# Attention's tasks in another order on each engine, in a fused attention and two-MLP kernel

### What is the reference?

```python
scores = scale * np.matmul(q, k.transpose(0, 1, 3, 2))
keep = (pos[None, :] < n_sink) | ((rel >= 0) & (rel < window))      # 4 sinks, window 128
scores = np.where(keep, scores, -1e9); scores = scores - scores.max(-1, keepdims=True)
a = np.exp(scores); a = a / (a.sum(-1, keepdims=True) + 1e-09)
attn_out = np.matmul(a, v)
h = x @ w_in;  g = P(h) / (Q(h) + 1e-6);          x = g @ w_out      # first MLP
h = x @ w_in2; g = h * (1 / (1 + exp(-1.702*h))); out = g @ w_out2   # second MLP
```

### What was edited?

It moves tasks in the lists and computes the same. V is split two steps later (n = 3). The q and k pieces are transposed and their high parts made at n = 3, 5 and 1 in place of 2, 5 and 0, and VectorE's low parts come one step after ScalarE's high parts (n = 4, 0, 2). Values go from 6 to 7 steps behind the scores. X's two high parts come at n = 5 and, in the next unit, n = 0, its low parts at n = 0 and 1. TensorE transposes probabilities before the q and k piece, GpSimd splits v before it normalises, and some orders inside a step change. What no longer fits in the loop (one block of values, a high part and two low parts of X) stands behind it. TensorE has one added wait, for the sinks' low part.

```diff
-    V_AT, X_AT = 1, NQ - 2
-    QK_AT = (2, 5, 0)
+    V_AT, X_AT = 3, NQ - 1
+    QK_AT = (3, 5, 1)
...
 # GpSimd
+                    if n in (V_AT + 1, V_AT + 2):
+                        v_low(u, n - V_AT - 1)
                     if u or n:
                         normalise(*divmod(NQ * u + n - 1, NQ))
-                    if n in (V_AT + 1, V_AT + 2):
-                        v_low(u, n - V_AT - 1)
...
 # TensorE
+                if c == 1:
+                    pe.wait_ge(qk_sink, u + 1)
...
-                    scores(u, n)
                     if u == 0 and n == 0:
                         transpose_qk(0, 1)
+                    scores(u, n)
+                    if gs >= T_LAG:
+                        transpose_probs(*divmod(gs - T_LAG, NQ))
                     if n == QK_AT[2]:
                         transpose_qk(u, 2)
-                    if gs >= T_LAG:
-                        transpose_probs(*divmod(gs - T_LAG, NQ))
+                    if gs > NQ:
+                        values(*divmod(gs - NQ - 1, NQ))
                     if n in QK_AT[0:2] and u + 1 < UNITS:
                         transpose_qk(u + 1, QK_AT.index(n))
-                    if u:
-                        values(u - 1, n)
...
+            values(u - 1, NQ - 1)
             values(u, 0)
...
 # ScalarE
+                    if u in W_UNITS and n == 3:
+                        w_high(W_UNITS.index(u))
...
                     exps(u, n)
+                    if n == X_AT and u:
+                        act.wait_ge(o_ready, 2 * u - 1)
+                        x_high(u - 1, *X_PARTS[0])
...
-                    if n >= X_AT and u:
-                        act.wait_ge(o_ready, 2 * (u - 1) + n - X_AT + 1)
-                        x_high(u - 1, *X_PARTS[n - X_AT])
+                    if n == 0 and u >= 2:
+                        act.wait_ge(o_ready, 2 * u - 2)
+                        x_high(u - 2, *X_PARTS[1])
...
-                    if u in W_UNITS and n == 3:
-                        w_high(W_UNITS.index(u))
...
+            act.wait_ge(o_ready, 2 * u)
+            x_high(u - 1, *X_PARTS[1])
...
 # VectorE
-                    if u == 0 and n < 2:
-                        qk_low(0, n + 1)
                     row_minima(u, n)
                     if gs:
                         sum_of(*divmod(gs - 1, NQ))
+                    if u == 0 and n < 2:
+                        qk_low(0, n + 1)
...
-                    if n == QK_AT[2] and u:
+                    if n == QK_AT[2] + 1 and u:
                         qk_low(u, 2)
-                    if n in QK_AT[0:2] and u + 1 < UNITS:
-                        qk_low(u + 1, QK_AT.index(n))
-                        if n == QK_AT[0]:
-                            qk_sinks_low(u + 1)
-                    if n >= X_AT and u:
-                        x_low(u - 1, n - X_AT + 1, *X_PARTS[n - X_AT])
+                    if n == QK_AT[0] + 1 and u + 1 < UNITS:
+                        qk_low(u + 1, 0)
+                    if n == 0 and u:
+                        qk_low(u, 1)
...
+                    if n == 0 and u >= 2:
+                        x_low(u - 2, 1, *X_PARTS[0])
+                    if n == 1 and u >= 2:
+                        x_low(u - 2, 2, *X_PARTS[1])
+                    if n == QK_AT[0] + 1 and u + 1 < UNITS:
+                        qk_sinks_low(u + 1)
...
+            x_low(u - 1, 1, *X_PARTS[0])
             sum_of(u, NQ - 1)
             scale_of(u, NQ - 1)
+            x_low(u - 1, 2, *X_PARTS[1])
```

More of the change, by code:

```diff
@@ L709, in _ @@
                         qk_high(u + 1, QK_AT.index(n))
-                    if n >= X_AT and u:
-                        act.wait_ge(o_ready, 2 * (u - 1) + n - X_AT + 1)
-                        x_high(u - 1, *X_PARTS[n - X_AT])
+                    if n == 0 and u >= 2:
+                        act.wait_ge(o_ready, 2 * u - 2)
+                        x_high(u - 2, *X_PARTS[1])
+                    if u == 0 and n == 3:
+                        v_sinks_high()
                     if n == V_AT:
                         v_high(u)
-                    if u == 0 and n == 3:
-                        v_sinks_high()
-                    if u in W_UNITS and n == 3:
-                        w_high(W_UNITS.index(u))
             u = UNITS - 1
```

### What does the profiler show before the change?

How to read it: one execution, slowest core, us unless ns; L and a number is a source line. 1 busy time by engine, 2 the same in 40 slices (tenths; PEclk the granted TensorE clock), 3 DMA queues, 4 the chain that set the end, 5 groups by cost and what they waited for, 6 DMA issues and landing times.

```text
span 698.5 us, 9393 instructions
## 1 busy us (share of the span) xinstructions
PE 666.5 (95%) x3240; PEld 548.0 (78%) x3240; DVE 408.5 (58%) x860; ACT 367.8 (53%) x732; POOL 155.3 (22%) x246
## 2 busy tenths in 40 slices
PE   4887888999999999999999999999999999999998
PEld 3776777888888887888878888888888888878886
DVE  5766666667888889888898886222222222232222
ACT  3767776568888766666688887211111211111112
POOL 5446464344544100000024444200000000000000
PEclk9999999789999999999999999999999999999999
DMA  5633333202222100000013332000001000010001
GB/s 118 174 73 69 69 69 69 84 2 90 91 92 91 61 0 1 1 0 1 0 31 100 110 93 91 1 1 0 1 8 54 1 0 1 0 61 1 0 1 60
DMA packets 64046, 30.88 MB, mean 44 GB/s; under 512 B 41856, under 2 KB 58240, under 8 KB 64000
## 3 DMA queue, kind: packets, MB, share of 16 engines
q1 hardware_dynamic: 63184, 30.10, 15.3%
q10 hardware_dynamic: 816, 0.20, 0.1%
HBM read 26.61 MB, written 3.15 MB: 43 GB/s over the span
## 4 chain that ended last, share of the span: by engine, by line
PE 80%; ACT 9%; DVE 7%; issue 3%; ACTq 1%; DMA 1%; DVEq 0%
PE bank L443 26%; PE bank L445 25%; PE bank L444 25%; ACT probs L676 3%; DVE probs L845 2%; ACT PT L663 1%; PE bank L454 1%; ACT qk_t L644 1%; PE bank L492 1%; DVE qk_t L811 1%; PE bank L493 1%; DVE X L970 1%; ACTq L221 1%; DMA out_dram<-den 1%; PE bank L500 0%
## 5 line engine op out<-in xcount | busy, mean ns | idle before, releaser
L443 PE MATMUL bank<-X,W 128*128 128x512 f32 x384 | 151.0, 393 | 0.0
L445 PE MATMUL bank<-X,W 128*128 128x512 f32 x384 | 150.7, 393 | 0.0
L444 PE MATMUL bank<-X,W 128*128 128x512 f32 x384 | 149.9, 390 | 0.0
L944 DVE TENSOR_TENSOR bank<-vm,bank 128x512 f32<-128x512 f32 x48 | 33.4, 696 | 185.7 <-ACT vm L755 185.7
L755 ACT ACTIVATE vm<-bank 128x512 f32<-128x512 f32 x48 | 28.9, 601 | 204.1 <-PE bank L445 204.1
L386 POOL TENSOR_TENSOR W<-stage,W 128x512 fp32r<-128x512 f32 x64 | 81.7, 1296 | 211.6 <-ACT W L638 211.6
L444 PEld LDWEIGHTS bank<-X,W 128*128 128x128 f32 x384 | 72.1, 188 | 16.6
L445 PEld LDWEIGHTS bank<-X,W 128*128 128x128 f32 x384 | 72.1, 188 | 16.6
L443 PEld LDWEIGHTS bank<-X,W 128*128 128x128 f32 x384 | 72.1, 188 | 16.0
L443 PE MATMUL bank<-G,W 128*128 128x512 f32 x192 | 76.0, 396 | 2.0 <-DVE G L908 1.1
L443 PE MATMUL bank<-W,G 128*128 128x512 f32 x192 | 76.1, 396 | 1.1 <-DVE den L952 1.1
(11 more groups left out here) (103 smaller groups left out, 1232.2 us busy)
## 6 DMA issues: line engine op xcount, KB each, us to landing
stage<-in_moe_w_in_dram SPq DMA_DIRECT2D x32, 256.0 KB, 2.7
stage<-in_moe_w_out_dram SPq DMA_DIRECT2D x32, 256.0 KB, 3.0
q_nat<-in_q_dram SPq DMA_DIRECT2D x48, 64.0 KB, 2.2
k_nat<-in_k_dram SPq DMA_DIRECT2D x48, 64.0 KB, 2.2
v_nat<-in_v_dram SPq DMA_DIRECT2D x16, 192.0 KB, 3.1
out_dram<-h SPq DMA_DIRECT2D x5, 256.0 KB, 2.0
out_dram<-den SPq DMA_DIRECT2D x5, 256.0 KB, 2.2
v_ex<-v_sp SPq DMA_DIRECT2D x4, 128.0 KB, 2.4
```

What stands on the lines that cost most here:

```text
L443: pe.matmul(o, wh, mh, start=start, stop=False, skip_group_check=skip)
L444: pe.matmul(o, wh, ml, start=False, stop=False, skip_group_check=skip)
L445: return pe.matmul(o, wl, mh, start=False, stop=stop, skip_group_check=skip)
L944: ve.tensor_tensor(gate_bank[f % 2][:, :], vm[:, f % 2, :], h_bank[f % 2][:, :], ALU.mult).then_inc(g_ready, 1)
```

### How fast was the old version?

| what | value |
|---|---|
| median of 3 runs | 699.91 us (697.18 to 701.01) |
| profiled execution: its own time | 700.66 us |
| profiled execution: span | 698.5 us |
| TensorE (PE) busy | 666.5 us, 95% |
| VectorE (DVE) busy | 408.5 us, 58% |
| ScalarE (ACT) busy | 367.8 us, 53% |
| GpSimd (POOL) busy | 155.3 us, 22% |

### Faster or slower?

New time over old: 0.9576, so faster.

| kernel | median, us | ratio to before, 95% interval |
|---|---|---|
| before (4 runs beside the change) | 698.54 | |
| after | 669.09 (668.54 to 669.95) | 0.9576 (0.9541 to 0.9611) |

The profiled execution has a span of 667.2 us (before 698.5).

What follows compares the result with a forecast made beforehand. TensorE was taken as next limit, 2.7 us a step if the clock stays: 12.6 us back, 1.5 us added behind the loop, 689 us. Weighed against nearer 680 with some clock regained, it said 687 us, range 676 to 697.

Steps and rivals of the forecast that it cites:

- where it acts: In attention, about the first 157 us; the MLPs, TensorE-bound from 160 us on, do not change.
- VectorE's three waits: In attention, VectorE's waits for ScalarE's q, k and X high parts, 34.3 us of 120, should nearly vanish.
- the next limit: In attention, TensorE limits next, at 2.7 us a step at a granted clock of 0.85 to 0.88.
- values now come a step after the low parts they read: In attention's steps, values come a step after the low parts they read; no size of its own given.
- if the clock stays, a step falls from 3.0 to about 2.7: In attention, at an unchanged clock, 42 steps with values in them give back 12.6 us.
- the 2.3 us that the prediction worked out for full clock: In attention, TensorE's busy time a step times the granted clock, an estimate of its need at full clock.
- the tail: Behind the loop, one block of values and two low parts of X are added, an estimate of 1.5 us.
- strongest counter-case: In attention, TensorE waits in bursts at unit boundaries, clock lower, steps 3.1 us, about 705 us; chance of slower 0.06.

### Why was the prediction wrong?

**The main cause of the 29.5 us.** Two rings between engines were cut, and both cuts count. A ring is here a pair of engines in which each waits for the other inside one step. In the kernel before, VectorE made each low part of q, k and X in the very step in which ScalarE made the high part, so its next row minima stood behind that wait. It waited 34.3 us in 120 us for these copies, and ScalarE 33.6 us for the minima; after the change the first wait is 0.5 us in 100 us. With these low parts alone put back, the kernel took 689.4 us, 20.3 more than the 669.1 of the full change. The other ring went over TensorE, once in each unit of six steps: its values, 6 steps behind the scores, needed the low part of the sinks' probabilities, which VectorE made in the same step behind the row minima, and the next scores stood behind those values. With values put back to 6 steps (and X's first low part placed so that it holds nobody up) the kernel took 684.1 us, 15.7 more than the same kernel with values 7 steps behind, 668.3. Seen from the kernel before, the change without the late low parts gave 9.8 us, and the change without the values' shift 15.9 us. So each cut pays alone, and together they give 29.5. The smaller moves of the change (the steps of q and k's pieces, the order of TensorE's tasks inside a step, GpSimd's split of v first) were in all of these kernels and are not priced apart. From the first step to the last, attention went from 136.6 to 106.5 us.

**Right: where it acts and which waits go.** The prediction put everything into attention and left the MLPs as they were; the spans behind the last step are the same 547 us. It said that VectorE's three waits would nearly vanish and most of ScalarE's with them: 34.3 us in 120 became 0.5 in 100, and 33.6 in 120 became 10.7 in 100. It also had TensorE as the next limit, and it is: busy 27.47 us of 28. Only in part right is that values now come a step after the low parts they read: this is new for the sinks' low part alone, once in a unit, as PT's were a step old already.

**Wrong: "if the clock stays, a step falls from 3.0 to about 2.7".** This term was mis-sized, and it carried the sum to its 687 us. The prediction took TensorE's busy time of 2.7 us a step, at a granted clock of 0.85 to 0.88, for a floor. It was not work of one speed but a mixture: stretches at 2.4 GHz with idle time in them, and stretches at 1.2 GHz in which TensorE was full. The same work of six steps shows it, at either end of the mixture:

```profile
51.65:68.67 17.02, 13.47 (x117) 11.71 (x116) 11.71 (x52) 12.50 (x37) 10.69 (x20) 1.00 0.32 71
...
121.27:141.39 20.12, 18.83 (x122) 16.70 (x122) 12.12 (x52) 12.78 (x40) 8.21 (x18) 0.75 0.26 72
```

At full clock throughout, a step took 2.84 us, and TensorE was busy 2.2 us of it (13.47 / 6); at a mean clock of 0.75 it was busy 3.1 of 3.35. So the 2.7 us were no floor: at full clock TensorE needs 2.2 us a step. The case in which its work gets denser and the clock stays low, to which the sum gave most weight, did not come. In the kernel before, stretches at the lower level come behind stretches with idle time. Three pairs of neighbouring stretches of 4 us, with the granted clock in the third column from the right:

```profile
88.00:92.00 4.00, 2.72 (x21) 2.25 (x20) 3.71 (x18) 2.77 (x8) 1.79 (x5) 1.00 0.00 0
92.00:96.00 4.00, 4.00 (x25) 3.58 (x24) 2.13 (x8) 2.89 (x11) 2.93 (x5) 0.59 0.60 131
...
124.00:128.00 4.00, 2.71 (x16) 2.29 (x16) 2.91 (x16) 3.42 (x12) 2.35 (x5) 0.86 0.01 4
128.00:132.00 4.00, 4.00 (x21) 3.54 (x21) 2.23 (x8) 1.67 (x6) 1.13 (x4) 0.50 0.82 207
...
144.00:148.00 4.00, 2.62 (x21) 2.04 (x20) 2.65 (x11) 2.19 (x6) 3.26 (x7) 0.92 0.00 0
148.00:152.00 4.00, 4.00 (x20) 4.00 (x20) 2.40 (x11) 1.97 (x6) 1.26 (x4) 0.50 0.00 0
```

Each time TensorE was busy about 2.7 us of 4, and in the next 4 us it was full at or near the lower level. Not every idle stretch ended so: from 60 to 64 us TensorE was busy 2.06 us of 4, and the clock stayed at 1.00 in the next 4. Steps at the lower level were as long as 4.1 us (VectorE's reciprocals, one a step, at 131.5, 135.6 and 139.5 us). After the first 32 us of the kernel after, the clock is 1.00 to the end of attention, and its step of 2.28 us (57.07 to 84.42 us, 12 steps) is the 2.3 us that the prediction worked out for full clock and then gave too little weight. 42 steps times (3.0 - 2.28) is 30.2 us, close to the measured 29.5.

The Trainium skill says in "Perfetto Trace Analysis", section "Identifying the Most-Contended Engine", that matmul busy time is not a good measure of how near TensorE is to its limit, and names the share of peak FLOPs and the weight loads' busy share in its place. This trace agrees on the first: from 76 to 104 us matmuls were busy 91% of the time before (25.50 of 28 us) with a quarter of the step's time still to be won, and 98% after. The weight loads' share moved no more, from 80% (22.49 us) to 86% (24.07 us), as it too is longer at the lower level: from 51.65 to 68.67 us, at full clock, it was 69% (11.71 us).

**How much is the clock's.** An estimate of 5 to 7 us of the 29.5, by two readings of the kernel before alone. Over the 143 us of its attention the granted clock was 0.88; a mean of two levels, half and full, makes that 24%, or 34 us, at the lower one. Unit by unit, the six steps at full clock took 17.02 us, five other units at 0.90 took 17.40 to 17.84, and the one at 0.75 took 20.12: over these seven units 6.0 us more than seven times 17.02, and the last four steps, at 0.79, come on top. And its executions differ in the clock with nothing changed: of thirteen on one chip the fastest took 696.44 us at a mean clock of 0.993 over the whole execution, the slowest 702.10 at 0.978. A straight line through the thirteen falls by 2.7 us for each 0.01 of clock, through seven others on a second chip by 3.4; from their mean of 0.982 up to 1.00 that is 5 to 6 us. The kernel with only the low parts put back bounds it less well: it has the same waits of VectorE for ScalarE's copies (27.6 us in 100 us; the kernel before 27.9), nearly the same step at full clock (2.79 us against 2.84), a clock of 0.99 over its attention, and took 689.4 us in place of 699.2, but it differs in more than the clock. A run that tried to hold the clock up by doing 96 score matmuls twice brought it from 0.88 to 0.94 and the time from 699.2 to 697.4 us in spite of the added work. The greater part of the 29.5 us is idle time of steps at full clock: 42 steps times (2.84 - 2.28) is 23.5 us.

The Trainium skill gives in "TensorE: Matmul & The Clock Gate", section "Terms", a penalty for time at half rate of the time spent there times one half; that would be an estimate of 17 us for 34 us. The two readings above give 5 to 7 us, so here the page's figure is too high. A likely reason, not tested apart, is that part of those stretches TensorE would have waited in at full clock too.

**Wrong, but small: the tail.** 1.5 us were added for one block of values and two low parts of X behind the loop. The time from the last step to the end is 546.9 us before and 546.7 after, so they cost nothing that shows.

**The slower side.** The prediction's strongest counter-case was that TensorE waits in bursts at unit boundaries and its clock falls. That did not happen in this order, but it is a true mechanism. It was seen where the late low parts were made without the values' shift. With the kernel before and only the low parts late, TensorE waited 12.4 us in 100 us for the bank of the q and k transposes and the kernel took 713.7 us. With the full change but values 6 steps behind, it waited 10.4 us in front of X's low part and the kernel took 709.3 us.

### What carries over to other kernels?

In a software pipeline over several in-order engines, look for every pair of tasks that hand a result across inside one step, and put the receiver a step later; then check that the later task does not hold a buffer which another engine now needs in that same step. That check is worth as much as the cut: the late low parts without the values' shift were 10 and 15 us slower than no change in two placements in which TensorE then waited for a bank, and 15.9 us faster in a third in which it did not. And before TensorE's busy time is taken for a floor, split it by granted clock, and read the floor from a stretch at full clock: here 2.2 us a step and not 2.7.

### What was not expected of the hardware?

- More matmuls, less time: 96 added ones raised the granted clock in attention from 0.88 to 0.94 and the kernel took 697.35 in place of 699.16 us (ratio 0.9968, 0.9943 to 0.9993). Its ten executions took 693.6 to 699.5 us, the fastest two at a clock of 0.998 over the whole execution and the slowest at 0.982.
- With values 6 steps behind, a single wait of 2.17 us on TensorE stood in a stretch of 4 us with 1.83 us busy; in the next 4 us the granted clock was 0.50, and equal transposes started 0.22 in place of 0.11 us apart.
- VectorE could wait as much as before for ScalarE's copies (27.6 us in 100 us) with the clock at 1.00: in the kernel with the low parts put back the granted clock was 1.00 from 48 us to the end of attention, with TensorE busy 25.2 us of the first 28 of them; the kernel before was busy 25.5 us of 28 at 0.88.
